# First score tile of the next head between the products with the values, row sums of heads 0 and 1 from SBUF, first weight blocks of layer one split by GpSimd

## What was changed

Four parts:

- `s` is loaded first, its 32 rows are scanned first, and the sums of heads 0 and 1 go from the SBUF tile `cum` to all partitions by a DMA; VectorE's own sums of these two heads are gone. The loads of `v` for head 0 and of the sums to HBM are issued behind it.
- TensorE does 44 matmuls on constants before the first score tile.
- In each head but the first and the last, the first score tile of the next head is no longer a block of its own behind the second transposes: its mask is put behind the second group of the products with the values, its two products between the products of the third group.
- The weights of blocks 0 and 1 of layer one are split by GpSimd in the turns of the last two heads, instead of by ScalarE and VectorE.

```diff
-            ones = sbuf("ones", [P, S], F32, start)
+            ones = sbuf("ones", [HEADS, S], F32, start)
...
         def _(sp):
+            sp.dma_start(s_rows[:], s.rearrange("b h s -> (b h) s")).then_inc(s_loaded, 16)
...
             load_qk(0, 0)
-            sp.dma_start(cum_b[0][:], s_flat[0:1, :].partition_broadcast(P)).then_inc(c_loaded[0], 16)
-            sp.dma_start(s_rows[:], s_flat).then_inc(s_loaded, 16)
             load_qk(1, 1)
-            sp.dma_start(cum_b[1][:], s_flat[1:2, :].partition_broadcast(P)).then_inc(c_loaded[1], 16)
+            sp.wait_ge(cum_done, 1)
+            for p in range(2):
+                sp.dma_start(cum_b[p][:], cum[p:p + 1, :].unsqueeze(1).to_broadcast([1, P, S])).then_inc(c_loaded[p], 16)
+            sp.dma_start(cum_dram, cum[:]).then_inc(cum_stored, 16)
             sp.wait_ge(pads_done, 1)
             load_v(0)
-            sp.wait_ge(cum_done, 1)
-            sp.dma_start(cum_dram, cum[:]).then_inc(cum_stored, 16)
...
+            def split_first(g):
+                a = g % 2
+                waits_apart(pool, (raw_loaded[a], 16 * (g // 2 + 1)))
+                pool.tensor_scalar(w1_plain(a)[:, 0], raw[:, a], 1.0, 1.0, ALU.mult, ALU.mult).then_inc(w1_hi_a_done, 1)
+                pool.wait_ge(w1_hi_a_done, g + 1)
+                pool.tensor_tensor(w1_plain(a)[:, 1], raw[:, a], w1_plain(a)[:, 0].bitcast(F32), ALU.subtract).then_inc(w1_lo_a_done, 1)
...
+                if u >= HEADS - 2:
+                    split_first(u - (HEADS - 2))
...
             pe.wait_ge(const_b_done, 2)
+            for _ in range(44):
+                nc.tensor.matmul(up[0][:, 0:P], ident_b[:], mask_b[:], start=True, stop=True)
...
+            def first_mask(m, p, i):
+                scores_wait(m, p, i)
+                bank = score_parts(i)[0][2]
+                nc.tensor.matmul(bank[:, i * P:(i + 1) * P], ident_b[:], mask_b[:], start=True, stop=False, skip_group_check=True)
+
+            def first_scores(m, p, i, n):
+                bank = score_parts(i)[0][2]
+                kk = (qk_his[p][:, 1], k_los[p])[n]
+                last = nc.tensor.matmul(bank, qk_his[p][:, 0, i * P:(i + 1) * P], kk[:, 0:width(i)], start=False, stop=(n == 1), skip_group_check=True)
+                if n == 1:
+                    last.then_inc(scores_done, 1)
...
+                    nc.tensor.matmul(bank, v2[:, c, 0], high, start=(c == 0), stop=False, skip_group_check=True)
+                    if score and c == 2:
+                        first_scores(*score, 0, 0)
+                    nc.tensor.matmul(bank, v2[:, c, 0], low, start=False, stop=False, skip_group_check=True)
+                    if score and c == 2:
+                        first_scores(*score, 0, 1)
+                    last = nc.tensor.matmul(bank, v2[:, c, 1], high, start=False, stop=(c == tiles - 1), skip_group_check=True)
+                    if score and c == 1:
+                        first_mask(*score, 0)
...
-                    times_values(*before(m, p), 1)
+                    times_values(*before(m, p), 1, score=None if final else after(m, p))
                 transpose_probs(m, p, 2)
                 if not final:
-                    scores(*after(m, p), 0)
+                    if first:
+                        scores(*after(m, p), 0)
                     scores(*after(m, p), 1)
...
-            own_sums(0)
+            dve.wait_ge(s_loaded, 16)
+            nc.vector.tensor_scalar(s_rows[:], s_rows[:], 0.0, UNSCALE, ALU.max, ALU.mult).then_inc(s_pos_done, 1)
+            dve.wait_ge(s_pos_done, 1)
+            nc.vector.tensor_tensor_scan(cum[:], ones[:], s_rows[:], 0.0, ALU.mult, ALU.add).then_inc(cum_done, 1)
             dve.wait_ge(qk_hi_done, 1)
             nc.vector.tensor_tensor(qk_his[0][D:P, 0, 0:S], qk_raws[0][D:P, 0], qk_his[0][D:P, 0, 0:S].bitcast(F32), ALU.subtract)\
                 .then_inc(q_first_done, 1)
-            dve.wait_ge(s_loaded, 16)
-            nc.vector.tensor_scalar(s_rows[:], s_rows[:], 0.0, UNSCALE, ALU.max, ALU.mult).then_inc(s_pos_done, 1)
-            dve.wait_ge(s_pos_done, 1)
-            nc.vector.tensor_tensor_scan(cum[:], ones[0:HEADS, :], s_rows[:], 0.0, ALU.mult, ALU.add).then_inc(cum_done, 1)
...
-            own_sums(1)
             attention(dve, head_alone)
```

More of the change, by code:

```diff
@@ L225, in chain_kernel @@
         s_loaded, s_pos_done, cum_done, cum_stored = sem("s_loaded"), sem("s_pos_done"), sem("cum_done"), sem("cum_stored")
-        own_pos_done, own_sums_done, q_first_done = sem("own_pos_done"), sem("own_sums_done"), sem("q_first_done")
+        q_first_done = sem("q_first_done")
         qk_loaded, v_loaded = [sem(f"qk_loaded{p}") for p in range(2)], sem("v_loaded")
@@ L331, in _ @@
         def _(sp):
-            s_flat = s.rearrange("b h s -> (b h) s")
+            sp.dma_start(s_rows[:], s.rearrange("b h s -> (b h) s")).then_inc(s_loaded, 16)
             def whole_tiles(flat, u):
@@ L598, in _, with scores_wait @@
             pe.wait_ge(const_b_done, 2)
+            for _ in range(44):
+                nc.tensor.matmul(up[0][:, 0:P], ident_b[:], mask_b[:], start=True, stop=True)
             pe.wait_ge(pads_done, 1)
             pe.wait_ge(ones_done, 1)
-            def scores(m, p, i):
+            def scores_wait(m, p, i):
                 u = 2 * m + p
-                q2, k_hi, k_lo = qk_his[p][:, 0], qk_his[p][:, 1], k_los[p]
                 if i == 0:
@@ L611, in scores @@
                 wait(pe, biased_done, QT * u + (i - 2 if i < 2 else i - 1 if i < QT - 1 else 0))
+            def scores(m, p, i):
+                scores_wait(m, p, i)
+                q2 = qk_his[p][:, 0]
                 for lo, hi, bank in score_parts(i):
                     diag = i * P < hi
-                    for n, kk in enumerate((k_hi, k_lo)):
+                    for n, kk in enumerate((qk_his[p][:, 1], k_los[p])):
                         last = nc.tensor.matmul(bank, q2[:, i * P:(i + 1) * P], kk[:, lo:hi], start=(n == 0), stop=(n == 1 and not diag))
@@ L628, in transpose_probs, with times_values @@
                 last.then_inc(pt_done, 1)
-            def times_values(m, p, a):
+            def times_values(m, p, a, score=None):
                 u = 2 * m + p
@@ L647, in times_values @@
                     high, low = (pt[:, c * ROW + lo:c * ROW + hi] for pt in (pt_his[p], pt_los[p]))
-                    nc.tensor.matmul(bank, v2[:, c, 0], high, start=(c == 0), stop=False)
-                    nc.tensor.matmul(bank, v2[:, c, 0], low, start=False, stop=False)
-                    last = nc.tensor.matmul(bank, v2[:, c, 1], high, start=False, stop=(c == tiles - 1))
+                    nc.tensor.matmul(bank, v2[:, c, 0], high, start=(c == 0), stop=False, skip_group_check=True)
[7 more added lines that the diff above has]
+                        first_mask(*score, 0)
                 last.then_inc(ot_done, 1)
@@ L901, in head_alone @@
                 if final:
-                    weights_high(0)
                     scale_input(0, 0, 0)
@@ L1024, in _ @@
                     nc.scalar.activation(h[:, g % 2, 0, HT:2 * HT], ya, ACT.Relu).then_inc(hy_hi_done, 1)
-                if g + 1 < NG:
+                if 2 <= g + 1 < NG:
                     weights_high(g + 1, 0)
@@ L1075, in bias_and_max @@
                 if i == 0:
[L1076 to L1079, removed]
+                    dve.wait_ge(c_loaded[p], 16 * (m + 1))
                 waits_apart(dve, (scores_done, QT * u + i + 1), (pt_done, QT * (u - 1) + i + 1))
@@ L1118, in head_alone @@
                     moments(0, 0)
-                if final:
-                    weights_low(0)
                 if not final:
```

## What the kernel has to compute

```python
scores = scale * np.matmul(q, k.transpose(0, 1, 3, 2))
cum = np.cumsum(np.maximum(s, 0.0), axis=-1)
bias = -(cum[:, :, :, None] - cum[:, :, None, :])
scores = np.where(causal, -1000000000.0, scores + np.minimum(bias, 0.0))
attn = np.exp(scores - np.max(scores, axis=-1, keepdims=True))
attn = attn / (np.sum(attn, axis=-1, keepdims=True) + 1e-09)
x = np.matmul(attn, v)                      # then heads side by side: (4, 576, 512)
xn = (x - mu) / np.sqrt(var + 1e-06) * g_ln
x = x + np.maximum(xn @ moe_w_ch1, 0.0) @ moe_w_ch2
u = x + (x.transpose(0, 2, 1) @ U @ V).transpose(0, 2, 1)
out = u + np.maximum(u @ moe2_w_ch1, 0.0) @ moe2_w_ch2
```

## Baseline

| what | before |
|---|---|
| median of 3 runs | 1059.2 us |
| profiled execution, its own time | 1055.69 us |
| span in the profile | 1053.9 us |
| TensorE (PE) busy | 1027.2 us, 97% |
| VectorE (DVE) / ScalarE (ACT) / GpSimd (POOL) busy | 740.4 / 498.1 / 446.3 us |
| PE busy, 0 to 10.5 us / 10.5 to 15 us | 0.00 / 1.58 us |
| PE busy, 80 to 150 us | 70.00 us |
| GpSimd busy, 45 to 80 us / 80 to 150 us | 33.39 / 64.13 us |
| PE busy, 230 to 240 us / 240 to 250 us | 8.01 / 7.64 us |
| landing of a broadcast of the sums from HBM, median | 4.1 us |

### One profiled run, no edit

How to read it: one execution, slowest core, us unless ns; L and a number is a source line. 1 busy time by engine, 2 the same in 40 slices (tenths; PEclk the granted TensorE clock), 3 DMA queues, 4 the chain that set the end, 5 groups by cost and what they waited for, 6 DMA issues and landing times.

```text
span 1053.9 us, 19319 instructions
## 1 busy us (share of the span) xinstructions
PE 1027.2 (97%) x6776; PEld 899.6 (85%) x6776; DVE 740.4 (70%) x1518; ACT 498.1 (47%) x978; POOL 446.3 (42%) x471
## 2 busy tenths in 40 slices
PE   4999999999999999999999999999999999999998
PEld 3788888878888889888888889889888898888987
DVE  7777777784785786787678679858657766866542
ACT  4778888873543443344344336434234333432321
POOL 5899999961642333423332333322322333323000
PEclk9999999999999999999999999999999999999999
DMA  5767667754323223112313533432232232132241
GB/s 167 203 198 195 193 192 191 193 142 142 113 81 101 80 81 97 64 61 81 120 61 103 178 100 111 144 106 78 84 120 89 92 113 88 61 118 83 61 140 40
DMA packets 118054, 122.91 MB, mean 117 GB/s; under 512 B 44192, under 2 KB 85152, under 8 KB 117984
## 3 DMA queue, kind: packets, MB, share of 16 engines
q1 hardware_dynamic: 117984, 121.99, 38.1%
HBM read 103.01 MB, written 18.95 MB: 116 GB/s over the span
## 4 chain that ended last, share of the span: by engine, by line
PE 90%; DVE 4%; POOL 2%; DMA 1%; issue 1%; ACT 1%; SPq 0%; POOLq 0%; DVEq 0%; ACTq 0%
PE ps_up L711 10%; PE ps_up L712 10%; PE ps_up L713 10%; PE ps_acc L758 7%; PE ps_acc L757 7%; PE ps_acc L759 7%; PE ps_s L758 6%; PE ps_s L757 5%; PE ps_s L759 5%; PE ps_s L616 4%; PE ps_up L627 3%; PE ps_x L650 2%; PE ps_x L649 2%; PE ps_x L648 2%; PE ps_up L694 2%; PE ps_acc L616 1%
## 5 line engine op out<-in xcount | busy, mean ns | idle before, releaser
L711 PE MATMUL ps_up<-z,w 128*128 128x256 f32 x896 | 254.8, 284 | 4.1 <-DVE h L1294 2.9
L712 PE MATMUL ps_up<-z,w 128*128 128x256 f32 x896 | 253.4, 283 | 0.0
L713 PE MATMUL ps_up<-z,w 128*128 128x256 f32 x896 | 253.4, 283 | 0.0
L549 POOL TENSOR_TENSOR w_f<-raw 128x256 f32<-128x256 f32 x64 | 64.2, 1003 | 407.0 <-DMA raw<-in_moe_w_ch 407.0
L711 PEld LDWEIGHTS ps_up<-z,w 128*128 128x128 f32 x896 | 171.2, 191 | 10.3 <-issue 3.5
L712 PEld LDWEIGHTS ps_up<-z,w 128*128 128x128 f32 x896 | 171.4, 191 | 5.0
L713 PEld LDWEIGHTS ps_up<-z,w 128*128 128x128 f32 x896 | 171.7, 192 | 0.0
L758 PE MATMUL ps_acc<-w_lo,h 128*128 128x512 f32 x320 | 126.8, 396 | 0.0
L757 PE MATMUL ps_acc<-w_hi,h 128*128 128x512 f32 x320 | 126.6, 396 | 0.0
L759 PE MATMUL ps_acc<-w_hi,h 128*128 128x512 f32 x320 | 126.1, 394 | 0.0
L1032 ACT ACTIVATE h<-cs 128x768 fp32r<-128x768 f32 x64 | 54.1, 846 | 127.5 <-DVE cs L1298 127.5
(11 more groups left out here) (167 smaller groups left out, 2489.7 us busy)
## 6 DMA issues: line engine op xcount, KB each, us to landing
raw<-in_moe_w_ch SPq DMA_DIRECT2D x80, 512.0 KB, 3.7
qk_raw<-in_q SPq DMA_DIRECT2D x32, 288.0 KB, 4.1
qk_raw<-in_k SPq DMA_DIRECT2D x32, 288.0 KB, 4.6
x_in<-x_dram SPq DMA_DIRECT2D x18, 512.0 KB, 4.2
cum_b<-cum_dram SPq DMA_DIRECT2D x30, 288.0 KB, 4.1
u_dram<-x_in SPq DMA_DIRECT2D x9, 512.0 KB, 2.8
v_raw<-in_v SPq DMA_DIRECT2D x32, 128.0 KB, 3.0
w_f<-in_moe_w_ch SPq DMA_DIRECT2D x16, 256.0 KB, 2.9
```

What stands on the lines that cost most here:

```text
L549: pool.tensor_tensor(to[:, I5, 1], a21, a22, ALU.add).then_inc(s1_done, 1)
L711: nc.tensor.matmul(bank, w_hi, z_hi, start=(start and c == 0), stop=False, skip_group_check=True)
L712: nc.tensor.matmul(bank, w_hi, z_lo, start=False, stop=False, skip_group_check=True)
L713: last = nc.tensor.matmul(bank, w_lo, z_hi, start=False, stop=(stop and c == 1), skip_group_check=True)
```

## On the chip

Run time went up by 1.3%.

The changed kernel takes 1071.76 us (median of 4 runs, 1071.52 to 1072.73) against 1058.38 us for the kernel before: ratio 1.0134, 95% interval 1.011 to 1.0157. It is slower by 13.4 us. The profiled execution took 1072.73 us (before: 1055.69), its span is 1070.9 us (before: 1053.9), so the two traces lie 17.0 us apart.

What follows compares the result with a forecast made beforehand. TensorE is busy almost without a break from about 30 to 225 us, so the change acts on its waits: start 4 + layer one 2.4 + heads 1.3 = 7.7 us off 1059.2, predicting 1051.5 us, range 1046.5 to 1056.5.

Steps and rivals of the forecast that it cites:

- A broadcast that lands in 4 to 5 us, as the loads of the sums do now: Start: the broadcast of the sums lands in 4 to 5 us, letting VectorE's first bias start near 12.3 us.
- GpSimd, 95% busy from 45 to 80 us, keeps the gain small and must now deliver 1.3 us sooner: Heads: GpSimd's load limits what the moved first score tile gains, 1.3 us over 30 heads.
- Some 0.05 us a head: Heads: the first score tile's start may hide between long products, 0.05 us a head, 1.3 us over 30 heads.
- I count 2.4: Layer one: TensorE's 2.4 us wait for VectorE's weight remainder goes, as GpSimd makes both first blocks; 2.4 us saved.
- The 4 us at the start: Start: scanning first saves 4.6 us, of which 4 are counted, since GpSimd and loads follow in the chain.
- 2.2 us from the earlier first bias: Start: VectorE's first bias starts near 12.3 us instead of 14.56, 2.2 us sooner.
- 2.4 from head 1's sums: Start: head 1's sums on VectorE no longer come between head 0's tiles, 2.4 us saved.
- The way in which it would end slower: Start and heads: SBUF-row broadcast far slower, say 15 us for both heads, and late keys stall TensorE; about 1063 us.

## Looking back

### Why the prediction was wrong

The forecast was 7.7 us faster; the kernel became 13.4 us slower. Two causes were run apart. The larger is the broadcast of the sums of heads 0 and 1 out of one SBUF row: with these sums broadcast from HBM instead, and the rest as changed, the kernel takes 1056.8 us instead of 1071.8, 15.0 us less. The other is a ring of waits through the one buffer of split values, which the first score tile closed by its new place: with the tile put back as a block, and nothing else changed, it takes 1060.9 us, 10.9 us less. With both put right, by sums from HBM and the tile as a block, it takes 1047.2 us, 11 us under the kernel before.

- **"A broadcast that lands in 4 to 5 us, as the loads of the sums do now": this step failed.** Landing times of broadcasts from HBM were taken for one from a single SBUF row. The two broadcasts of 288 KB landed after a median of 18.5 us, with 28 GB/s in the stretch from 10.5 to 15 us while the DMA engines were busy 92% of the time; from HBM the same amount lands in about 4.1. The page "SBUF — State Buffer" of the Trainium skill (section on the DMA port swizzle) gives 27.6 GB/s, measured, for transfers on partitions 0 to 3, which share one of 16 ports; the trace's 28 GB/s is the same size, though no run here shows that the port is the limit. VectorE's first bias (the sums added to a score tile) came at 18.8 us instead of the 12.3 forecast (before: 14.6), head 1's at 28.2 (before: 20.3). From HBM, with the store ahead of it, the first bias came at 10.8.
- **What queues behind a slow transfer was left out of the sum.** The load of head 0's values was issued in the same queue behind the two broadcasts and the store of the sums, and its issue alone took 11.0 us; GpSimd stood idle 16.6 us for these values. The queries and keys of head 2 came behind them, issued from 27.1 us on, against 9.1 with the sums from HBM. By head 2 the kernel was 12.8 us late, where 4 us early was forecast.
- **"GpSimd, 95% busy from 45 to 80 us, keeps the gain small and must now deliver 1.3 us sooner": this step failed too, with the right engine but the wrong mechanism.** GpSimd's share of busy time was weighed, not what it waits for: the sum counted a gain of 1.3 us over the heads, and they lost 8.3. Before, the values' products waited for no keys. Now the mask of the next head's first score tile stands in the middle of them and waits for that head's keys; GpSimd makes the keys after it has split a head's values, and that split waits for the same products to free the buffer. One turn of this ring takes 7.03 us: 1.20 on TensorE from mask to the last product, the rest GpSimd's two splits and the gaps between. TensorE's own work per head is under that (6.73 us before, with no wait in it), so 7.04 us became the time from one head to the next, with 9.4 us of waits in 29 heads. GpSimd was not short of time: it stood idle up to 0.9 us a head while TensorE waited for it. With a second buffer for the split values (and the sums from HBM) the same order and work ran at 6.62 us a head, and the kernel took 1045.5 us against 1056.8 without that buffer.
- **"Some 0.05 us a head" for the tile between long products: the idea was right, the size half.** With the ring open a head takes 6.62 us against 6.73 with the tile as a block: 0.1 us a head. In the change as it was made, none of it could be seen. (30 heads of 0.05 us are 1.5 us, of which the sum had 1.3.)
- **"I count 2.4" at layer one: right.** TensorE's wait at block 1 of layer one is gone and 2.5 us came back there, and 0.9 us more between the last head and block 0, which had not been counted.
- **The 4 us at the start were there to be had from the other source, but not as they were added up.** With the sums from HBM, the 384-column score product of head 0 started at 11.15 us against 14.88 before, and that of head 2 at 23.90 against 28.07: 4.2 us. The forecast had 2.2 us from the earlier first bias and 2.4 from head 1's sums; here the first came to 3.7 and the second to about 0.4. The step and scan on 32 rows were done at 4.5 us, not near 7.3, since they took 0.46 and 1.36 us and not the 1.56 and 2.4 of the kernel before; that paid for the 2.5 us of the store that the way through HBM needs, and that the sums came out alike is luck.
- **The way in which it would end slower was named and priced at 1063 us, with a chance of 0.07 for a slower end.** It was this one, a slow broadcast out of the row and late keys. The second broadcast landed 22.9 us after its issue, even later than the 15 us supposed there for both, and what it held up behind it and the lateness of the keys in each of 29 heads were not in the price. The chance was far too small for a transfer of which no row of the profile showed the like.

Open: what in the single row makes the broadcast slow; what the 44 constant matmuls bring, which was not run alone; and how much of the late start is TensorE at its lower clock (below). Why GpSimd's other order (keys ahead of values) gave 1079.6 us was read from its trace only as far as the late values and the late load of keys.

### What to carry to other kernels

A landing time holds for its source as well as its size: before a transfer is moved from HBM to a single SBUF row, look for a row with such a source, and price what stands behind it in the same queue. Before an instruction with a wait is moved up into a group of others, list who waits for that group's end and follow the list round: if it comes back to what the moved instruction waits for, and the sum of that ring is longer than the work of the busiest engine, that sum is the new period, however idle each engine in it looks. Here a second buffer at one place of the ring opened it, while a new order of the work only moved the wait.

### What the runs showed of the hardware that was not expected

- The two steps over 32 rows took 0.46 and 1.36 us after, at 2.66 and 3.14 us, while GpSimd stood idle; before, at 10.6 and 12.2 us, they took about 1.56 and 2.43, while GpSimd was busy 4.34 of 4.50 us. Code and shapes are the same. In the kernel before itself, the like scan over 128 rows took 1.36 us at 7.68, when GpSimd had nothing under way until 8.61. That GpSimd slowed VectorE is argued from this, no run isolates it. The page "SBUF — State Buffer" of the Trainium skill (section on who interferes with whom) states that VectorE's work with two SBUF inputs contends with GpSimd's reads; the scan, which has two, agrees. The step before it has one input and was slowed as well, of which that sentence says nothing.
- In the changed kernel TensorE's granted clock was 0.50 (1.2 of 2.4 GHz) from 10.5 to 20 us: it had done its constants and two score tiles and then stood still for the sums. It was 0.50 again from 30 to 38 us, after TensorE had stood still from 26 to 28 us; in the kernel before it was 1.00 in all these stretches. The same three transposes took 0.72 us then and 0.38 in the steady stretch, at 1.00 (rows of the chain of waits):

```profile
38.36 0.72 PE ps_up L657 x3
...
152.27 0.38 PE ps_up L657 x3
```

- A small score tile costs less between long products than as a block: as a block it took 0.25 us of TensorE's chain (0.18 + 0.07), and with it spread among the products with the values, and no wait left, a head was 0.1 us shorter.
